# Unread full-array matmuls, reciprocals and key products moved, in the scan of a chunked state recurrence with two dense blocks behind it

## The chip, the cores and the metric

The kernel runs on one core of a Trainium2 chip. The metric is the device time of one execution in microseconds, here the median of several runs. A core has a matmul engine (TensorE, PE in the profile, with weight loads as PEld), a vector engine (DVE), a scalar engine (ACT), GpSimd (POOL) and SyncE (SP), which issues the transfers. Each runs its own list of instructions in order, and they wait for one another by semaphores.

## What is computed

Thirty-two heads (4 batches of 8) of 768 steps with 40 channels go through a recurrence of a 40x40 state. Then two dense blocks follow, on 3072 tokens of 320 channels.

```python
for t in range(S):                       # S = 768, state (B, H, 40, 40)
    y[:, :, t] = np.einsum('bhd,bhde->bhe', rt, state)
    Sa = np.einsum('bhde,bhe->bhd', state, at)
    state_decay = state * wt[:, :, None, :] - np.einsum('bhd,bhe->bhde', Sa, bt)
    state = state_decay + np.einsum('bhd,bhe->bhde', vt, kt)
...
return (a * b @ w_out)                   # a = x @ w_a, b = x @ w_b
...
for e in range(E):                       # E = 4 experts, p normalised
    h = np.maximum(x @ w1[e], 0.0)
    out += p[:, e:e + 1] * (h @ w2[e])
```

## The kernel before

The scan takes the heads in 16 pairs; the second head of a pair lies 64 partitions behind the first. The 768 steps are cut into 12 chunks of 64, and the chunks into two groups of six (`g` = 0 and 1). Within a chunk the recurrence becomes matrix products and the inverse of a 64x64 triangular matrix; between chunks the state is carried by eleven steps.

A turn (`pe_turn_of`, L449, and its like for the other engines) works on two pairs at once: the front part of pair n and the rear part of pair n-1. The order of the instructions in a turn is written out by hand for each engine, with the front and the rear interleaved. There are 17 turns: the first has no rear part, the last no front part. `over_turns` (L918) runs the middle ones in a loop, two turns per iteration.

The front part: products of the scaled keys (`pe_mb`, L232, lines L240 and L245; it waits for the prepared operands, `prep`), transposes of the keys in three groups (`pe_turn_kb`, L249, line L254), then the inverse of the 32x32 diagonal blocks in four levels. Each level is a product (`pe_level_z`, line L297), a mask on DVE (L665), a second product (`pe_level_s`, line L307), an addition and a 32x32 transpose on DVE (L671, L675), for both groups. Two joins (L321, L323) make 64x64 of the 32x32 blocks, and L264, L274 and L286 are further products of the front part.

The rear part: the taps (`pe_tap`, line L337, which waits for the diagonal copies, `tfd`), L351, products against the inverse (L361), eleven steps (`pe_step`, L365), two `ut` products (`pe_ut`, L385, line L397), L408, the r products (L426, L427), and the outputs (L443, L446). A step c makes two products of keys and values (L375), waits for ACT to have copied the state of step c-1 (L566), and adds two products with that state (L382). The two banks of the state take turns. In a turn's list the steps 1 to 6 stand among the levels 1 to 3, the steps 7 to 10 among the joins, the third group of key transposes, L274 and L286; the first `ut` stands ahead of step 6, the second behind L286 and half of the r products.

Meanwhile DVE and POOL prepare the next pair, n+1. DVE makes cumulated decays (L634) and then twelve reciprocals of them, one per chunk (`dve_inverse`, L636, line L641). POOL (`pool_turn_of`, L854) keeps the decays (L840), scales `a` (L826) and the keys in two halves (`pool_kb`, L828, line L833; the first half needs six reciprocals, the second all twelve), and copies the diagonal blocks of pair n behind the last level (`pool_diagonal`, L843, line L850, four copies). Before, the second half of the keys comes behind the diagonal copies.

SP loads in each turn the rows of v, r and v turned, the raw operands of pair n+2 (which wait for `prep`), and stores the outputs of pair n-1. Behind the scan the dense blocks run, with matmuls of 512 and 320 columns over the full array (L1069, L1077 to L1079).

Of the kernel before, what the change touches and what calls it, by code (L numbers as in the profile page):

```python
# [11 lines left out]
P = 128  # L12
# [8 lines left out]
CK = 64  # L21
CN = S // CK
NG = CN // 2
# [14 lines left out]
NP = 3  # L38
# [27 lines left out]
def build(nc, wflat, w2, a2, kb2, rT, vT, vtok, wa, wb, wo, w1, w2e, dp, out):  # L66
# [4 lines left out]
    with top:  # L71
        def sem(name):
            return top.enter_context(nc.semaphore(name))

        def pair_of(name):
            return [sem(f"{name}{p}") for p in range(2)]

        s = dict(
            fill=sem("constants_filled"), zeroed=sem("zeros_filled"), const=sem("const_built"), begun=sem("small_tiles_begun"),
            raw=pair_of("raw_loaded"), vk=pair_of("v_rows_loaded"), rv=sem("r_and_v_loaded"),  # L80
            win=sem("decay_steps"), save=sem("decays_kept"), prep=sem("operands_ready"),
            af=pair_of("front_full"), ae=pair_of("front_free"),
            df=pair_of("back_full"), de=pair_of("back_free"),
            hf=pair_of("level_full"), he=pair_of("level_free"),
            sf=pair_of("state_full"), se=pair_of("state_free"),
            ti=pair_of("inverse_begun"), tt=pair_of("inverse_turned"), tc=pair_of("inverse_columns_begun"),
# [8 lines left out]
        def sb(stack, name, shape, dt=F32):  # L95
            return stack.enter_context(nc.sbuf_tensor(name, shape, dt))
# [4 lines left out]
        ident = sb(top, "ident", [P, P])  # L101
# [4 lines left out]
        ones = sb(scan, "ones", [P, CN * (CK + 1)])  # L106
# [59 lines left out]
        dpool = [psc.enter_context(nc.psum_tensor(f"back{p}", [P, 512], F32)) for p in range(2)]  # L166
# [15 lines left out]
        mm, tr = nc.tensor.matmul, nc.tensor.transpose  # L182

        def eh(h):
            return slice(HB * h, HB * h + D)
# [13 lines left out]
        def chunks(g):  # L199
            return range(g * NG, g * NG + NG)  # L200

        def cut(bank, n, cols, at_=0):
            return bank[:, at_:at_ + n * cols].rearrange("p (c t) -> p c t", t=cols)
# [16 lines left out]
        def d_free(eng, m, use):  # L220
            b, k = use
            eng.wait_ge(s["de"][b], ND[b] * m + k)
# [5 lines left out]
        def d_done(eng, m, use):  # L228
            b, k = use
            eng.wait_ge(s["de"][b], ND[b] * m + k + 1)  # L230
# [123 lines left out]
        def pe_against(pe, m, u, name, part, g):  # L354
# [7 lines left out]
                              start=True, stop=True)  # L362
            last.then_inc(s["df"][use[0]], 1)

        def pe_step(pe, m, u, c):  # L365
            b = c % 2
            if c == 0:
                pe.wait_ge(s["vk"][u], 32 * (m - u) + 64)
                for g in range(2):
                    d_done(pe, m, D_USE["tap"][g])  # L370
            pe.wait_ge(s["se"][b], NS[b] * m + c // 2)
            pe.sem_inc(s["begun"])
            o = sps[b]
            for h in range(2):
                i = mm(o[eh(h), 0:D], kbt[u][:, c, h, :], vu[u][:, h, c, :], start=True, stop=(c == 0))  # L375
            if c:
                if c == 1:
                    d_done(pe, m, D_USE["mct"])
                pe.wait_ge(s["se"][1 - b], NS[1 - b] * m + (c - 1) // 2 + 1)
                pe.sem_inc(s["begun"])  # L380
                for h in range(2):
                    i = mm(o[eh(h), 0:D], mct[:, h, c, :], st[:, c, :], start=False, stop=True)  # L382
            i.then_inc(s["sf"][b], 1)

        def pe_ut(pe, m, g):  # L385
            use = D_USE["ut"][g]
            o = cut(dpool[use[0]], NG, CK)
            if g:
                d_done(pe, m, D_USE["tat"][1])
                pe.wait_ge(s["se"][0], NS[0] * m + 6)  # L390
            else:
                pe.wait_ge(s["se"][0], NS[0] * m + 3)
            d_free(pe, m, use)
            pe.sem_inc(s["begun"])
            for i, c in enumerate(chunks(g)):
                for h in range(2):
                    last = mm(o[eh(h), i, :], st[eh(h), c, :], tat[eh(h), c, :], start=True, stop=True)  # L397
            last.then_inc(s["df"][use[0]], 1)
# [323 lines left out]
        def dve_turn_of(dve, n, u, first, last):  # L722
            m, w = n - 1, 1 - u
            here, back = not last, not first

            def front(f, *a):
                if here:
                    f(dve, n, *a)

            def rear(f, *a):  # L730
                if back:
                    f(dve, m, *a)

            def ahead(f, *a):
                if here:
                    f(dve, n + 1, *a)

            front(dve_begin, 0)
            front(dve_begin, 1)
            front(dve_unit, 0)  # L740
            front(dve_columns, 0)
            front(dve_unit, 1)
            front(dve_columns, 1)
            ahead(dve_clip, w)
            front(dve_level_z, 0, 0)
            front(dve_level_z, 0, 1)
            rear(dve_mct)
            ahead(dve_steps, w, 0)
            front(dve_level_s, 0, 0)
            front(dve_level_t, 0, 0)  # L750
            ahead(dve_steps, w, 1)
            front(dve_level_s, 0, 1)
            front(dve_level_t, 0, 1)
            ahead(dve_steps, w, 2)
            front(dve_level_z, 1, 0)
            front(dve_km, 0)
            front(dve_level_z, 1, 1)
            ahead(dve_steps, w, 3)
            front(dve_level_s, 1, 0)
            front(dve_level_t, 1, 0)  # L760
            ahead(dve_inverse, 0)
            front(dve_level_s, 1, 1)
            front(dve_level_t, 1, 1)
            ahead(dve_inverse, 1)
            front(dve_level_z, 2, 0)
            front(dve_km, 1)
            front(dve_level_z, 2, 1)
            ahead(dve_inverse, 2)
            front(dve_level_s, 2, 0)
            front(dve_level_t, 2, 0)  # L770
            ahead(dve_inverse, 3)
            front(dve_level_s, 2, 1)
            front(dve_level_t, 2, 1)
            ahead(dve_inverse, 4)
            front(dve_level_z, 3, 0)
            ahead(dve_inverse, 5)
            front(dve_level_z, 3, 1)
            ahead(dve_inverse, 6)
            front(dve_level_s, 3, 0)
            front(dve_level_t, 3, 0)  # L780
            rear(dve_ut, 0)
            front(dve_level_s, 3, 1)
            front(dve_level_t, 3, 1)
            for c in range(7, CN):
                ahead(dve_inverse, c)
            if last:
                dve_flag(dve)
            rear(dve_rr, 0, 0)
            rear(dve_rr, 1, 0)
            rear(dve_ut, 1)  # L790
            rear(dve_rr, 0, 1)
            rear(dve_rr, 1, 1)
            rear(dve_y, w, 0)
            rear(dve_y, w, 1)
            if here:
                dve_check(dve, n, u)
# [31 lines left out]
        def pool_kb(pool, m, u, g):  # L828
            pool.wait_ge(s["win"], NWIN * m + 1 + CN // SQ + NG * (g + 1))
            if not (isinstance(m, int) and m < 2):  # L830
                a_full(pool, m - 2, A_USE["turn"][2])
                a_full(pool, m - 2, A_USE["km"][1])
            gt(kb[u][:, grp(g), :, :], rkb[u][:, :, grp(g), :].rearrange("p a c t -> p c a t"),  # L833
               winv[:, grp(g), :].unsqueeze(2).to_broadcast([ER, NG, 2, CK]), ALU.mult).then_inc(s["prep"], 1)
# [8 lines left out]
        def pool_diagonal(pool, n, u):  # L843
            for g in range(2):
                pool.wait_ge(s["he"][g], NH * n + 2 * len(SMALL))
            if not (isinstance(n, int) and n < 2):
                d_full(pool, n - 2, D_USE["pt"][1])
            pool.wait_ge(s["prep"], NP * (n + 1) + 2)
            for b in range(4):
                gt(tf[u][blk(b), :, blk(b % 2)], tc[blk(b), :, :],  # L850
                   ones[blk(b), 0:CN * BK].rearrange("p (c t) -> p c t", t=BK), ALU.mult).then_inc(s["tfd"], 1)
            pool.wait_ge(s["tfd"], 4 * n + 4)

        def pool_turn_of(pool, n, u, first, last):  # L854
            if last:
                return
            pool_keep(pool, n, u)
            pool_at(pool, n + 1, 1 - u)
            pool_kb(pool, n + 1, 1 - u, 0)
            pool_diagonal(pool, n, u)  # L860
            pool_kb(pool, n + 1, 1 - u, 1)

        def sp_raw(sp, m, u, src):
            if not (isinstance(m, int) and m < 2):
# [759 lines left out]
```

## Time and profile before

| what | us |
|---|---|
| median of 3 runs (2174.41 to 2177.52) | 2176.84 |
| profiled execution, whole | 2190.63 |
| its span, first to last instruction | 2188.9 |
| PE busy in the span | 2012.0 |
| DVE busy | 644.7 |
| ACT busy | 523.7 |
| POOL busy | 491.4 |

The rows of the profile are read thus. A busy time is that in which an engine has an instruction under way; for PE the ends of matmuls are modelled, and many small ones overlap. The granted clock is a share of 2.4 GHz: 1.00 is 2.4 GHz and 0.50 is 1.2 GHz, and a mean between them is a mixture over a stretch. The idle time before an instruction is put down to what released it; "issue" means that nothing the profile shows held the engine back. A line is that of the kernel's source, and `x48` are 48 instructions that follow one another. One fp32 matmul stands as two instructions; a transpose on PE stands as one.

### The profile page before, as it was taken

The numbers are of one execution on the slowest core, as the hardware profiler recorded it, in microseconds if no ns is written. First come the engines' busy times: TensorE is split into PE (matmuls) and PEld (weight loads), VectorE is DVE, ScalarE is ACT, GpSimd is POOL, SyncE is SP. The second block draws the span as 40 slices with busy tenths as digits, with TensorE's granted clock in tenths as the row PEclk, the third lists the DMA queues.
The fourth block names the chain that finished last, engine by engine and source line by source line (L and its number), as shares of the span: only waits on it lengthen the run. The fifth ranks groups of instructions, "written<-read, shape, count | busy, mean of one in ns | idle before, by whom it ended". The sixth has DMA issues, their size and how long they took to land.

```text
span 2188.9 us, 76389 instructions
## 1 busy us (share of the span) xinstructions
PE 2012.0 (92%) x33448; PEld 1821.2 (83%) x33448; DVE 644.7 (29%) x1391; ACT 523.7 (24%) x1099; POOL 491.4 (22%) x408
## 2 busy tenths in 40 slices
PE   4988898888898888899699999999999999999998
PEld 3878888778888878788588888888999999999998
DVE  5333333333333333333211111112222222222222
ACT  1212221212212212212242222232123223223221
POOL 3201121201121201121283223242113114114000
PEclk9755555555555555555799999999999999999999
DMA  3111101111101111101230000010001001001000
GB/s 92 29 47 46 47 13 37 47 47 46 42 22 34 47 47 46 47 11 39 89 98 15 15 1 29 0 46 7 1 4 50 1 0 53 0 0 39 24 21 27
DMA packets 64438, 71.50 MB, mean 33 GB/s; under 512 B 31081, under 2 KB 53610, under 8 KB 64170
## 3 DMA queue, kind: packets, MB, share of 16 engines
q1 hardware_dynamic: 64170, 67.25, 11.0%
q8 instruction: 251, 4.11, 0.8%
q14 instruction: 17, 0.14, 0.0%
HBM read 59.36 MB, written 7.87 MB: 31 GB/s over the span
## 4 chain that ended last, share of the span: by engine, by line
PE 90%; issue 6%; ACT 1%; POOL 1%; DVE 1%; DMA 1%; SPq 1%; DVEq 0%; POOLq 0%
PE hps L1069 27%; PE ops L1079 7%; PE ops L1078 7%; PE ops L1077 7%; PE level L307 5%; PE level L297 4%; PE back L361 4%; PE state L375 2%; PE back L397 2%; PE front L274 2%; PE front L264 2%; PE back L337 2%; PE back L443 2%; PE front L286 2%; PE front L240 2%
## 5 line engine op out<-in xcount | busy, mean ns | idle before, releaser
L1069 PE MATMUL hps<-xh,wA 128*128 128x512 f32 x1320 | 350.4, 395 | 18.0 <-ACT xh L1205 11.4
L1069 PEld LDWEIGHTS hps<-xh,wA 128*128 128x128 f32 x1320 | 239.6, 189 | 55.6 <-issue 11.6
L1376 DVE SCALAR_TENSOR_TENSOR hl<-hps,hh 128x512 fp32r<-128x512 f32 x192 | 132.8, 692 | 494.7 <-ACT hh L1248 494.7
L1079 PE MATMUL ops<-wB,hl 128*128 128x320 f32 x768 | 237.3, 309 | 0.0
L1078 PE MATMUL ops<-wB,hh 128*128 128x320 f32 x768 | 237.1, 309 | 0.0
L1077 PE MATMUL ops<-wB,hh 128*128 128x320 f32 x768 | 236.5, 308 | 0.0
L1248 ACT ACTIVATE hh<-hps 128x512 fp32r<-128x512 f32 x192 | 115.0, 599 | 501.6 <-PE hps L1069 501.6
L1069 PE MATMUL hps<-xl,wA 128*128 128x512 f32 x792 | 223.6, 391 | 0.0
L1069 PEld LDWEIGHTS hps<-xl,wA 128*128 128x128 f32 x792 | 149.6, 189 | 33.0
L1451 POOL TENSOR_TENSOR xl<-x,xh 128x1536 fp32r<-128x1536 f32 x23 | 80.8, 3514 | 411.7 <-ACT xh L1210 411.7
L1077 PEld LDWEIGHTS ops<-wB,hh 128*128 128x128 f32 x768 | 144.2, 188 | 6.5
L1078 PEld LDWEIGHTS ops<-wB,hh 128*128 128x128 f32 x768 | 144.2, 188 | 6.5
L307 PE MATMUL level<-zs,tt 32*32 32x16 f32 x6144 | 111.6, 206 | 39.0 <-issue 38.7
L1353 DVE TENSOR_TENSOR ab<-asb,hps 128x512 f32<-128x512 f32 x72 | 49.5, 687 | 329.4 <-ACT asb L1230 329.4
L1458 POOL TENSOR_TENSOR hl<-ab,hh 128x512 fp32r<-128x512 f32 x72 | 93.3, 1296 | 233.4 <-ACT hh L1234 233.0
L1079 PEld LDWEIGHTS ops<-wB,hl 128*128 128x128 f32 x768 | 144.2, 188 | 0.0
L297 PE MATMUL level<-tc,nt 32*32 32x16 f32 x6144 | 106.7, 203 | 37.9 <-issue 36.9
L307 PEld LDWEIGHTS level<-zs,tt 32*32 32x32 f32 x6144 | 94.8, 141 | 55.7 <-issue 48.2
L297 PEld LDWEIGHTS level<-tc,nt 32*32 32x32 f32 x6144 | 90.3, 138 | 56.6 <-issue 50.9
L566 ACT ACTIVATE st<-state,wins 104x40 f32<-104x40 f32 x176 | 51.7, 294 | 254.1 <-PE state L382 190.3
L833 POOL TENSOR_TENSOR kb<-rkb,winv 104x768 f32<-104x768 f32 x34 | 61.4, 1807 | 200.2 <-DVE winv L641 196.7
L641 DVE RECIPROCAL winv<-win 104x64 f32<-104x64 f32 x204 | 98.2, 511 | 0.0
(146 smaller groups left out, 3465.6 us busy)
## 6 DMA issues: line engine op xcount, KB each, us to landing
rkb<-in_kb SPq DMA_DIRECT2D x72, 120.0 KB
raw<-in_w SPq DMA_DIRECT2D x32, 192.0 KB, 2.3
raw<-in_w2e SPq DMA_DIRECT2D x32, 160.0 KB, 2.2
vu<-in_vtok SPq DMA_DIRECT2D x64, 60.0 KB, 2.8
wn<-in_wflat SPq DMA_DIRECT2D x16, 240.0 KB, 5.2
rz<-in_rT SPq DMA_DIRECT2D x32, 120.0 KB
vt<-in_vT SPq DMA_DIRECT2D x32, 120.0 KB
xd<-yt SPq DMA_DIRECT2D x32, 120.0 KB
```

The lines of the kernel that those rows point to most:

```text
L297: last = mm(half[g][blk(b), i * 16:i * 16 + 16], nt[blk(b), c, 0:BK], upper(tc[blk(b), c, :], SMALL[l]), start=True, stop=True)
L307: last = mm(half[g][blk(b), i * 16:i * 16 + 16], tt[blk(b), c, :], zs[blk(b), c, :], start=True, stop=True)
L361: last = mm(o[eh(h), i, :], xr2[u][bh(h), c, part * D:part * D + D], tf[u][bh(h), c, :], start=True, stop=True)
L641: nc.vector.reciprocal(winv[:, c, :], win[:, c, 1:CK + 1]).then_inc(s["win"], 1)
L1069: i = nc.tensor.matmul(hps[:, bank, :], w[:, k, :], (xl if low else xh)[par][:, x, :], start=(q == 0), stop=(q == len(PASSES) - 1))
L1077: nc.tensor.matmul(o, hh[:, f % 4, cols], w[:, 0, :], start=(f == 0), stop=False)
L1078: nc.tensor.matmul(o, hh[:, f % 4, cols], w[:, 1, :], start=False, stop=False)
L1079: i = nc.tensor.matmul(o, hl[:, f % 4, cols], w[:, 0, :], start=False, stop=(f == groups - 1))
L1248: nc.scalar.activation(hh[:, f % 4, :], hps[:, f % 4, :], ACT.Relu).then_inc(d["hh"], 1)
L1376: nc.vector.scalar_tensor_tensor(out=hl[:, f % 4, :], in0=hps[:, f % 4, :], scalar=0.0, in1=hh[:, f % 4, :].bitcast(F32), op0=ALU.max, op1 ...
L1451: nc.gpsimd.tensor_tensor(xl[par][:, :, :], x2[:, :, bass.ds(n * TT, TT)], xh[par][:, :, :].bitcast(F32), ALU.subtract).then_inc(d["xl"], 1)
L1458: nc.gpsimd.tensor_tensor(hl[:, f % 4, :], ab[:, f % 2, :], hh[:, f % 4, :].bitcast(F32), ALU.subtract).then_inc(d["hl"], 1)
```

## The change

It has three parts. A matmul over the whole array (identity times ones, 128 columns) is issued ahead of each step's products and ahead of each `ut` product; it writes columns of the same PSUM bank that nothing reads. On DVE the twelve reciprocals of the next pair are issued in groups of three, two, two, two, two and one between the levels 1 to 3, where they stood one at a time with five behind the last level. On POOL the second half of the next pair's keys is made ahead of the diagonal copies, which therefore wait for all three preparations.

```diff
+        def pe_unread(bank):
+            mm(bank[:, NG * CK:NG * CK + P], ident[:, :], ones[:, 0:P], start=True, stop=True)
...
         def pe_step(pe, m, u, c):
...
             o = sps[b]
+            pe_unread(o)
             for h in range(2):
                 i = mm(o[eh(h), 0:D], kbt[u][:, c, h, :], vu[u][:, h, c, :], start=True, stop=(c == 0))
...
             pe.sem_inc(s["begun"])
+            pe_unread(dpool[use[0]])
             for i, c in enumerate(chunks(g)):
                 for h in range(2):
                     last = mm(o[eh(h), i, :], st[eh(h), c, :], tat[eh(h), c, :], start=True, stop=True)
...
             front(dve_level_t, 1, 0)
-            ahead(dve_inverse, 0)
+            for c in (0, 1, 2):
+                ahead(dve_inverse, c)
             front(dve_level_s, 1, 1)
             front(dve_level_t, 1, 1)
-            ahead(dve_inverse, 1)
+            for c in (3, 4):
+                ahead(dve_inverse, c)
             front(dve_level_z, 2, 0)
             front(dve_km, 1)
             front(dve_level_z, 2, 1)
-            ahead(dve_inverse, 2)
+            for c in (5, 6):
+                ahead(dve_inverse, c)
             front(dve_level_s, 2, 0)
             front(dve_level_t, 2, 0)
-            ahead(dve_inverse, 3)
+            for c in (7, 8):
+                ahead(dve_inverse, c)
             front(dve_level_s, 2, 1)
             front(dve_level_t, 2, 1)
-            ahead(dve_inverse, 4)
+            for c in (9, 10):
+                ahead(dve_inverse, c)
             front(dve_level_z, 3, 0)
-            ahead(dve_inverse, 5)
+            ahead(dve_inverse, 11)
             front(dve_level_z, 3, 1)
-            ahead(dve_inverse, 6)
...
             front(dve_level_t, 3, 1)
-            for c in range(7, CN):
-                ahead(dve_inverse, c)
...
-            pool.wait_ge(s["prep"], NP * (n + 1) + 2)
+            pool.wait_ge(s["prep"], NP * (n + 1) + NP)
...
             pool_kb(pool, n + 1, 1 - u, 0)
+            pool_kb(pool, n + 1, 1 - u, 1)
             pool_diagonal(pool, n, u)
-            pool_kb(pool, n + 1, 1 - u, 1)
```

## Rows read from the trace of the kernel before

**Rows 1.** The page: span, busy times, and 40 equal slices of the span.

```profile
span 2188.9 us, 76389 instructions
...
PE 2012.0 (92%) x33448; PEld 1821.2 (83%) x33448; DVE 644.7 (29%) x1391; ACT 523.7 (24%) x1099; POOL 491.4 (22%) x408
...
PEclk9755555555555555555799999999999999999999
```

**Rows 2.** Windows of three whole turns: length, busy times, granted clock, transfers.

```profile
core 0: us, PE busy (x) PEld busy (x) DVE busy (x) ACT busy (x) POOL busy (x), PEclk, DMA share, GB/s
...
453.90:522.60 68.70, 57.09 (x1724) 52.08 (x1722) 25.98 (x64) 13.61 (x37) 12.93 (x9) 0.60 0.15 41
522.60:588.00 65.40, 59.91 (x1720) 54.96 (x1720) 22.71 (x58) 13.72 (x37) 9.24 (x7) 0.53 0.15 36
588.00:651.40 63.40, 56.75 (x1724) 51.75 (x1720) 26.03 (x64) 13.49 (x37) 12.93 (x9) 0.60 0.16 44
```

**Rows 3.** Windows within the turn from 321.7 and the next one's start.

```profile
324.50:331.30 6.80, 5.22 (x219) 4.73 (x216) 3.82 (x10) 3.22 (x9) 0.00 (x0) 1.00 0.58 138
331.30:343.40 12.10, 9.96 (x358) 8.97 (x357) 5.25 (x15) 1.08 (x3) 1.68 (x1) 0.50 0.34 105
343.40:359.50 16.10, 14.63 (x520) 12.88 (x513) 7.27 (x20) 2.65 (x7) 1.81 (x1) 0.50 0.02 4
359.50:365.50 6.00, 5.44 (x131) 4.51 (x124) 2.71 (x7) 3.10 (x10) 4.83 (x5) 0.50 0.01 3
365.50:372.30 6.80, 6.80 (x132) 6.56 (x129) 0.00 (x0) 2.22 (x7) 0.94 (x1) 0.50 0.02 5
372.30:379.10 6.80, 6.09 (x142) 5.93 (x141) 1.67 (x3) 0.72 (x2) 0.00 (x0) 0.50 0.01 2
379.10:382.50 3.40, 3.40 (x68) 3.28 (x66) 1.12 (x2) 0.00 (x0) 0.00 (x0) 0.50 0.00 0
382.50:385.90 3.40, 1.41 (x48) 1.25 (x44) 2.23 (x4) 0.00 (x0) 1.30 (x1) 1.00 0.13 42
...
392.70:396.10 3.40, 3.40 (x44) 3.23 (x42) 1.06 (x4) 1.93 (x6) 0.00 (x0) 0.50 0.69 203
396.10:403.00 6.90, 4.87 (x273) 4.26 (x271) 4.03 (x11) 1.22 (x4) 0.00 (x0) 0.99 0.50 136
```

**Rows 4.** Timeline of PE: start, length, engine, line, instructions; idle time before.

```profile
324.85 1.88 PE L337 MATMUL back<-xr,tf 64*64 64x80 f32 x48 [0.31 <-issue]
326.66 0.93 PE L254 MATMUL front<-ident,kb 104*128 104x104 f32 x8
...
362.78 0.96 PE L254 MATMUL front<-ident,kb 104*128 104x104 f32 x4
...
391.75 3.47 PE L337 MATMUL back<-xr,tf 64*64 64x80 f32 x48 [0.22 <-issue]
...
1054.08 0.28 PE L382 MATMUL state<-st,mct 104*40 104x40 f32 x4 [0.41 <-ACT st L566]
```

**Rows 5.** Waits from 62.4 to 1041 (us, times, longest), and one on the timeline.

```profile
PE level L307 <- issue: 35.7, 41, 2.6
```

```profile
387.03 1.49 PE L240 MATMUL front<-kb,at 40*64 40x32 f32 x24 [3.12 <-issue]
```

**Rows 6.** Timeline of DVE and POOL in the turn from 321.7.

```profile
343.54 0.26 DVE L671 TENSOR_TENSOR tc<-level,tc 128x96 f32<-128x96 f32 x1 [1.16 <-PE level L307]
...
353.29 0.26 DVE L665 TENSOR_TENSOR zs<-level,zmc 128x96 f32<-128x96 f32 x1 [0.45 <-PE level L297]
...
360.23 2.15 DVE L641 RECIPROCAL winv<-win 104x64 f32<-104x64 f32 x5
373.21 0.56 DVE L705 TENSOR_TENSOR rm<-back,masku 128x384 f32<-128x384 f32 x1 [10.83 <-PE back L427]
...
360.20 4.19 POOL L850 TENSOR_TENSOR tf<-tc,ones 32x384 f32<-32x384 f32 x4 [4.14 <-DVE tc L671]
364.63 1.81 POOL L833 TENSOR_TENSOR kb<-rkb,winv 104x768 f32<-104x768 f32 x1 [0.25 <-POOL tf L850]
```

## The prediction, made before the change was run

> **What bounds the kernel now.** I read four views, from wide to narrow. The page first [rows 1]: TensorE (PE) is busy nearly all of the span, and the row of granted clocks stands at 5 to 7 tenths for the first half of the slices, the scan, and at 9 in the second half, the dense layers, which the change doesn't touch. So the scan is TensorE time, most of it at 1.2 GHz, the lower of the two levels. Then the windows of whole turns [rows 2]: a turn takes some 65 us, and PE is busy for 57 to 60 of them. Then the windows of one turn, the one from 321.7 to 387.0 [rows 3]: the clock is at 2.4 GHz behind the turn's start, falls, stays at 1.2 GHz from 331.3 to 382.5, and rises at 382.5. Last, the waits [rows 5]: where PE stands still in the scan, nothing that the profile shows holds it ("issue"). The group shown, one of several, has 35.7 us of that in 15 turns, and the longest come about the turn's start, right after the clock was high: before 387.03 PE had stood for 3.12 us. So two things bound a turn: the streaming of small matmuls at 1.2 GHz, and stalls in which instructions don't come.
>
> What the clock follows is seen in [rows 3]. Being busy isn't it: from 365.5 to 372.3 PE is busy for 6.80 of 6.80 us and the clock stays at 0.50. The rises come behind the second output product (L443, L446, 128 and 104 rows of the array; 379.1 to 382.5), and behind the 64-row taps (L337) with the eight full-width transposes (L254; 392.7 to 396.1). The level matmuls use 32x32 of the array, the km and state products 40 columns or rows. So I read: matmuls that fill the array carry the clock, narrow ones don't.
>
> The Trainium skill, TensorE: Matmul & The Clock Gate, "What's actually happening", says that the clock is released by how busy TensorE has recently been. By busy time alone the row just named speaks against it. Read so, the unread matmuls would add work to an engine that is busy anyway and move no clock; the sum would then be the first rival's.
>
> **The unread matmuls, price.** Each pe_step issues one (11 a turn, before L375), each pe_ut one (2 a turn, before L397): 13 a turn, in 16 turns. It is a 128x128 fp32 matmul of 128 columns. fp32 matmuls stand in the trace as two records (a level's group has 24 matmuls, 48 records), and the nearest rows are the transposes L254, one record each, 104 columns [rows 4]: four take 0.96 us at 1.2 GHz, 0.24 apiece; eight take 0.93 at 2.4 GHz, 0.12 apiece. Two records: 0.48 and 0.24. I take 0.5 and 0.25 us. Upper end by width, 128/104: 0.59 and 0.30. Lower end: nothing, where the matmul fills a stall for instructions, since such a stall is set by their arrival and not by the array. The stalls before L307 alone are 2.4 us a turn (35.7 in 15 turns) [rows 5], part of them at the turn's start; I let 1.0 us a turn of the price vanish there.
>
> **The unread matmuls, gain.** In the turn shown the steps 6 to 9 and the four transposes of the third group stand between 359.5 and 365.5 us [rows 3]. That stretch gets four full-array matmuls more, beside the transposes. This is the nearest thing to the stretch that raises the clock today (taps and eight transposes), so I put the new rise in its middle, near 363, instead of 382.5. From step 2 to step 6 (343.4 to 359.5) the steps stand 4 us apart with narrow matmuls between them, one unread matmul in each gap; I expect no rise there. From 363 to 382.5 PE is busy for about 18.6 us (16.3 in the three windows from 365.5, and nine tenths of the 2.5 us before). What 2.4 GHz makes of it: the taps L337 take 3.47 us at 1.2 GHz and 1.88 at 2.4 [rows 4], a factor of 0.54; the transposes 0.24 and 0.12 apiece. I take 0.57, as very short matmuls gain less: 18.6 x 0.43 = 8.0 us. Behind step 10 come L286, the r products and L408, all narrow, and I expect the clock to fall there in some turns until the second ut and the outputs raise it again: four fifths of 8.0 is 6.4. With a fast PE the state copies are late next: in the last turn, at 2.4 GHz, a step waits up to 0.41 us for ACT [rows 4]. Three steps at 0.3 take back 0.9. Gain: 5.5 us a turn.
>
> Cost: steps 0 to 7 and the first ut at 1.2 GHz, 9 x 0.5 = 4.5, less the 1.0 that vanishes in stalls, 3.5; four more at 2.4 GHz, 4 x 0.25 = 1.0. Together 4.5 us. Net 5.5 - 4.5 = 1.0 us a turn. In the last turn, which has no front part, the steps wait for ACT anyway; I count it at nothing. 15 turns x 1.0 = 15 us.
>
> **The reciprocals.** Twelve a turn before and after; three, two, two, two, two and one now stand in the gaps of levels 1 to 3, where one or none stood, and the last five no longer run together behind the last level. The DVE is idle in those gaps [rows 6]: before 343.54 it had waited 1.16 us for PE, and two more reciprocals of 0.51 take 1.02. The tightest gap is that before 353.29: 0.45 against one more of 0.51, so the level product behind it may come 0.1 us later. The five that go (2.15 us at 360.23) were followed by a wait of 10.83 us, so nothing is won either. Queued behind a reciprocal that comes too late are the level copies on DVE, and PE waits for those; if PE ran at 2.4 GHz there, the gaps would shrink, and up to 0.5 us in each of five places, 2.5 us a turn, would come to light. I take nothing, because PE stays at 1.2 GHz there in my forecast.
>
> **The keys ahead of the diagonal.** POOL's second kb (1.81 us at 364.63) moves ahead of the four diagonal copies (4.19 us from 360.20) [rows 6]. The copies now wait for all three preparations, the copies are queued behind kb, and the next turn's taps wait for the copies. The last reciprocal comes by about 354.5, so kb ends near 356.5 and the copies start at 360.2 as before. The next turn's first product, which needs kb, starts at 387.03 [rows 5], 20 us after kb's old end at 366.4: nothing is won. SP's loads that wait for the keys stand behind the last output's store in its queue, so they don't start earlier. Should the last reciprocal be late by more than 3.5 us, the copies would slip; their reader, the taps at 391.75 [rows 4], comes 27 us after their end, so the cost is zero then too.
>
> **How the sum stands to the runs.** The profiled execution took 2190.63 us, 1.7 us around a span of 2188.9. The median of the three runs is 2176.84, 13.8 less. The difference of 15 us is taken off the median: 2162 us.
>
> **The rivals.** (a) *No earlier rise.* Four unread matmuls in 6 us don't do what taps and eight transposes do. Then all 13 cost 0.5, less 1.0 hidden: 5.5 x 16 = 88 us, 2265; with 0.59 and nothing hidden, 123 us, 2300. For it: PE is busy for 5.44 of the 6.0 us of that stretch today, four transposes among them, at 0.50. Against it: both rises shown follow stretches that hold matmuls over nearly the full height or width of the array, and this one would hold more of them. It decides by how long the clock is high in addition: at 0.43 us won for each us, some 13 us a turn are needed to pay 4.5 and the waits on ACT. (b) *A late rise*, only at step 10. Won: 13 us x 0.43 x 0.8 - 0.9 = 3.6; paid: 12 x 0.5 - 1.0 + 0.25 = 5.25. That is 1.65 x 15 = 25 us slower, 2202. The skill's same page, "PE-mode transpose", says that transposes don't count as busy for this clock; if that held, it would be this case. The rise behind the eight transposes in [rows 3] leans against it, though the taps share that stretch. (c) *High all through.* Once high, the clock might hold through the steps. From 331.3 to 363 PE is busy for some 28 us (9.96 and 14.63 in two windows of [rows 3], and nine tenths of 3.5); 0.43 of it is 12, less stalls for instructions that grow with the speed. [Rows 2] say how much: turns with a mean clock of 0.53, 0.60 and 0.60 took 65.4, 68.7 and 63.4 us, so a higher clock is often eaten by stalls. I leave 4 to 7 us a turn, with the 1.0 above 75 to 120 us: about 2080. (d) *Nothing to measure*: the stalls eat just what the clock gives, 2177.
>
> **How the numbers follow.** My forecast (2145 to 2172) has 0.46, (a) 0.18, (b) 0.15, (c) 0.13, (d) 0.08. A measurement tells about 0.2% from no change, 4.4 us. Faster: 0.46 + 0.13 = 0.59, slower 0.33, same 0.08. The range from 2100 to 2230 leaves out most of (a) and half of (c).
>
> **What would show it.** Right: the granted clock at 1.0 from about step 7 to the outputs, L274 and L286 near 1.6 us instead of 2.8; L297 and L361 between steps 1 and 5 as before but 0.5 us more from step to step; DVE's waits in the levels shorter, PE's unchanged; turns near 64 us. Wrong: a rise at the outputs as before, turns near 70 (a); a high clock between steps 1 and 5 (c); PE waiting for DVE level copies (the reciprocals weren't free); or PE's stalls at the turn's start moved into the stretch that got the clock.

## The result and the profile after

The changed kernel takes 2272.57 us (2265.55 to 2275.96, 4 runs) against 2177.18 (2174.41 to 2177.86, 4 runs) for the kernel before on the same chip: a ratio of 1.0436, interval 1.041 to 1.0463. It is slower by 95 us where 15 less were forecast. The first rival, no earlier rise of the clock, had stood at 2265. The ratios in this document leave out executions more than 1.5% above the fastest of the same kernel: two of the ten of e10, the traced one among them, and one of the ten of e12.

The page of the changed kernel, to be set beside [rows 1]; the last line is a group of instructions (line, engine, operation, tiles, count, then busy time and mean ns of one, then idle time before):

```profile
span 2270.2 us, 77227 instructions
...
PE 2139.8 (94%) x33864; PEld 1917.8 (84%) x33864; DVE 645.3 (28%) x1391; ACT 526.0 (23%) x1099; POOL 491.5 (22%) x408
...
PEclk9665555555555555555679999999999999999999
...
L367 PE MATMUL state<-ones,ident 128*128 128x128 f32 x352 | 132.2, 477 | 0.4
```

DVE, ACT and POOL are busy as before. PE is busy for 128 us more, and the clocks of the scan still stand at 5 and 6 tenths. In the trace the dense blocks start at 1164.9 us, where they started at 1082.5: all of the loss is in the scan. A trace is of one execution: the one of the kernel before was 13.8 us above the median (2190.63), so the two spans lie only 81 us apart, and the figures per turn below understate the loss by some 0.9 us (13.8 in 16 turns, an estimate).

Windows of 14 turns with a front and a rear part, first of the kernel before, then of the changed one (length, PE, PEld, DVE, ACT, POOL, granted clock, transfers):

```profile
62.40:980.50 918.10, 808.88 (x24080) 740.27 (x24080) 339.42 (x851) 190.42 (x518) 153.35 (x111) 0.58 0.14 38
```

```profile
60.90:1052.30 991.40, 925.18 (x24444) 829.11 (x24444) 339.72 (x851) 191.66 (x518) 153.38 (x111) 0.57 0.13 34
```

A turn went from 65.6 to 70.8 us. PE's busy time in it went from 57.8 to 66.1, its idle time from 7.8 to 4.7. So 8.3 us a turn were paid, less idle time took back 3.1, and the clock gave nothing: 0.58 and 0.57.

Now the stretch in which the new rise was to come. These are windows of one turn of the changed kernel, to be set beside [rows 3]:

```profile
361.20:379.50 18.30, 18.12 (x560) 15.62 (x559) 8.57 (x24) 2.65 (x7) 3.62 (x2) 0.50 0.02 4
379.50:388.30 8.80, 8.80 (x162) 7.45 (x155) 0.66 (x3) 4.18 (x13) 3.95 (x4) 0.50 0.01 2
388.30:395.90 7.60, 7.60 (x140) 7.22 (x140) 0.30 (x1) 1.44 (x3) 0.00 (x0) 0.50 0.01 2
395.90:402.70 6.80, 6.09 (x128) 5.71 (x126) 1.85 (x4) 0.54 (x1) 0.00 (x0) 0.50 0.01 2
402.70:406.40 3.70, 3.70 (x72) 3.58 (x70) 1.20 (x3) 0.00 (x0) 0.00 (x0) 0.50 0.02 4
406.40:409.80 3.40, 0.99 (x34) 0.83 (x30) 1.68 (x3) 0.00 (x0) 1.72 (x1) 1.00 0.20 66
```

The second line holds the steps 6 to 9 with their four unread matmuls and the four transposes. PE is busy for every one of its 8.80 us, and the clock is 0.50 there and in all that follows until the outputs are under way. The rise at 406.4 comes where it came before. The timeline of PE in the second window (start, length, line, instructions); the last line is from the kernel before:

```profile
380.67 1.49 PE L321 MATMUL level<-tc,nt 32*32 32x32 f32 x48
382.09 0.80 PE L367 MATMUL state<-ones,ident 128*128 128x128 f32 x2
382.81 0.36 PE L380 MATMUL state<-vu,kbt 128*40 128x40 f32 x4
382.97 0.34 PE L387 MATMUL state<-st,mct 104*40 104x40 f32 x4
383.24 0.96 PE L254 MATMUL front<-ident,kb 104*128 104x104 f32 x4
...
387.59 2.79 PE L274 MATMUL front<-ident,at 40*64 40x40 f32 x48
...
365.94 2.79 PE L274 MATMUL front<-ident,at 40*64 40x40 f32 x48
```

From the start of an unread matmul to the next instruction 0.72 us pass (382.09 to 382.81), and L274, which comes right behind step 9, takes 2.79 us, as before. It does so in each of the 14 turns of the window, before and after the change.

### The profile page after: what moved, and what is told of

It reads as the page before. It is cut to its first block, busy times and chain, and to the rows that moved or that the text cites. A ratio compares the mean times of both kernels' runs of the same rounds, so it can differ in the third digit from the quotient of the medians.

```text
span 2270.2 us, 77227 instructions
## 1 busy us (share of the span) xinstructions
PE 2139.8 (94%) x33864; PEld 1917.8 (84%) x33864; DVE 645.3 (28%) x1391; ACT 526.0 (23%) x1099; POOL 491.5 (22%) x408
## 4 chain that ended last, share of the span: by engine, by line
PE 92%; issue 4%; POOL 1%; DVE 1%; DMA 1%; ACT 1%; SPq 1%; DVEq 0%; POOLq 0%; ACTq 0%
PE hps L1077 26%; PE ops L1087 7%; PE ops L1086 7%; PE ops L1085 7%; PE state L367 5%; PE level L307 4%; PE level L297 4%; PE back L361 4%; PE state L380 2%; PE front L264 2%; PE back L403 2%; PE front L274 2%; PE back L337 2%; PE front L286 2%; PE back L449 2%
## 5 line engine op out<-in xcount | busy, mean ns | idle before, releaser
L367 PE MATMUL state<-ones,ident 128*128 128x128 f32 x352 | 132.2, 477 | 0.4
L307 PE MATMUL level<-zs,tt 32*32 32x16 f32 x6144 | 108.7, 207 | 18.3 <-issue 17.7
L307 PEld LDWEIGHTS level<-zs,tt 32*32 32x32 f32 x6144 | 93.5, 144 | 32.4 <-issue 25.1
L297 PE MATMUL level<-tc,nt 32*32 32x16 f32 x6144 | 101.9, 204 | 5.1 <-issue 4.4
L297 PEld LDWEIGHTS level<-tc,nt 32*32 32x32 f32 x6144 | 88.4, 139 | 20.6 <-issue 13.8
L848 POOL TENSOR_TENSOR wins<-win,ones 104x780 f32<-104x780 f32 x16 | 29.4, 1839 | 336.2 <-DVE yt L718 336.1
```

The source lines that it names most:

```text
L297: last = mm(half[g][blk(b), i * 16:i * 16 + 16], nt[blk(b), c, 0:BK], upper(tc[blk(b), c, :], SMALL[l]), start=True, stop=True)
L307: last = mm(half[g][blk(b), i * 16:i * 16 + 16], tt[blk(b), c, :], zs[blk(b), c, :], start=True, stop=True)
L367: mm(bank[:, NG * CK:NG * CK + P], ident[:, :], ones[:, 0:P], start=True, stop=True)
```

## The experiments

Each ratio is to the kernel before, run beside it on the same chip, with its 95% interval. The expectations of e1 to e4 in us had a kernel before of 2177 us in mind; on their chip it took 2191.26, so they are read here as ratios. The unread matmuls are `U` in the table, their shape as array rows x array columns, moving columns.

| run | what it has | ratio | interval |
|---|---|---|---|
| the change | 13 U of 128x128, 128; both moves | 1.0436 | 1.041 to 1.0463 |
| e1_dense_data | the same with key data as operands | 1.0407 | 1.0371 to 1.0443 |
| e2_unread_only | the U of the change, no moves | 1.0400 | 1.0366 to 1.0433 |
| e3_order_only | the moves, no U | 1.0006 | 0.9991 to 1.0021 |
| e4_tiny_unread | 13 U of 32x32, 16; both moves | 1.0139 | 1.0108 to 1.0171 |
| e7_weights_few_columns | 13 U of 128x128, 16; both moves | 1.0279 | 1.0257 to 1.0300 |
| e5_two_wide_step9 | two U of 512 columns at step 9 | 1.0042 | 1.0018 to 1.0066 |
| e8_two_wide_step7 | two U of 512 columns at step 7 | 1.0008 | 0.9992 to 1.0024 |
| e6_wide_every_step | one U of 512 columns at each step | 1.0008 | 0.9981 to 1.0035 |
| e9_wide_every_step_order | the same, with the moves | 1.0063 | 1.0036 to 1.0090 |
| e10_wide_from_step3 | U of 512 columns at steps 3 to 10 | 1.0018 | 0.9982 to 1.0053 |
| e11_half_wide_from_step3 | U of 256 columns at steps 3 to 10 | 1.0391 | 1.0349 to 1.0433 |
| e12_wide_from_step3_order | 512 columns at steps 3 to 10, moves | 1.0001 | 0.9975 to 1.0026 |

**The three parts apart.**

```diff
 e2: the kernel before, with pe_unread defined as in the change
+            pe_unread(o)                       # in pe_step, and in pe_ut
 e3: the changed kernel
-            pe_unread(o)
-            pe_unread(dpool[use[0]])
```

> The kernel before with the unread matmuls alone; reciprocals and key products stand as before. If the whole loss comes from the unread matmuls: 2265 to 2280, as the changed kernel. If moving the reciprocals or the keys costs part of it: 2200 to 2260.

> The kernel before with the reciprocals and the key products moved, no unread matmuls. If these moves are free, as the idle gaps of DVE and POOL say: 2172 to 2182. If a level copy comes late behind a reciprocal: 0.5 us or more in each of 15 turns, over 2185. If they bring something by themselves: under 2170.

The moves alone: 1.0006. The unread matmuls alone: 1.0400, the whole loss within the intervals. So reciprocals and keys cost nothing here, as the prediction had it. The DVE of the changed kernel shows why; these rows answer [rows 6] (idle time before an instruction in brackets):

```profile
359.98 1.33 DVE L647 RECIPROCAL winv<-win 104x64 f32<-104x64 f32 x3
362.06 0.26 DVE L677 TENSOR_TENSOR tc<-level,tc 128x96 f32<-128x96 f32 x1 [0.74 <-PE level L307]
...
364.00 0.26 DVE L671 TENSOR_TENSOR zs<-level,zmc 128x96 f32<-128x96 f32 x1 [0.42 <-PE level L297]
...
372.61 0.26 DVE L671 TENSOR_TENSOR zs<-level,zmc 128x96 f32<-128x96 f32 x1 [0.40 <-PE level L297]
```

Behind every group of reciprocals of this turn DVE still waits for PE. POOL, in the same turn:

```profile
373.40 1.81 POOL L841 TENSOR_TENSOR kb<-rkb,winv 104x768 f32<-104x768 f32 x1 [4.10 <-DVE winv L647]
380.21 4.18 POOL L858 TENSOR_TENSOR tf<-tc,ones 32x384 f32<-32x384 f32 x4 [5.00 <-DVE tc L677]
```

The second half of the keys is done 5.0 us before the diagonal copies can start.

**Is it the data?**

```diff
-            mm(bank[:, NG * CK:NG * CK + P], ident[:, :], ones[:, 0:P], start=True, stop=True)
+            k_ = kbt[u][:, :, :, :].rearrange("p c h e -> p (c h e)")
+            mm(bank[:, NG * CK:NG * CK + P], k_[:, 0:P], k_[:, 2 * P:3 * P], start=True, stop=True)
```

> The changed kernel, but the 13 unread matmuls of a turn take keys of the pair as both operands, dense numbers, in place of identity and ones. Same shape, same count, same length. Theory D (what identity and ones lack is data: an array fed with zeros and ones doesn't count for the clock): the granted clock rises by step 9, some 20 us ahead of the turn's outputs, the turn falls from 71 to 63 to 66 us, the median to 2140 to 2200. Theory S (single full-array matmuls several us apart are too little whatever they hold): the clock rises only at the outputs as in the changed kernel, 2265 to 2280.

1.0407, and the windows of its 14 turns:

```profile
61.00:1060.40 999.40, 926.47 (x24446) 828.37 (x24446) 339.59 (x851) 191.79 (x518) 153.36 (x111) 0.57 0.13 34
```

The mean clock is 0.57 with data as with identity and ones, and L274 takes 2.79 us in all 14 turns. Theory D falls: what the array is fed with doesn't matter here.

**What of a small unread matmul costs what?** The next two cut it, with the same instructions in the same order.

```diff
 e4:
-            mm(bank[:, NG * CK:NG * CK + P], ident[:, :], ones[:, 0:P], start=True, stop=True)
+            mm(bank[0:BK, NG * CK:NG * CK + 16], ident[0:BK, 0:BK], ones[0:BK, 0:16], start=True, stop=True)
 e7:
+            mm(bank[:, NG * CK:NG * CK + 16], ident[:, :], ones[:, 0:16], start=True, stop=True)
```

> The changed kernel with each unread matmul cut to 32x32 of the array and 16 columns: the same number of instructions, waits and order, hardly any array time. If the loss is array time (0.72 us from the start of an unread matmul to the next instruction, 13 a turn): 2175 to 2190. If it is the instructions themselves (52 more a turn to be fetched, in the order they stand in): 2230 to 2275.

> The changed kernel with each unread matmul cut from 128 to 16 columns, over the same 128x128 weights. The changed kernel's 0.72 us from an unread matmul to the next instruction is more than my 0.5. If that is the loading of 128 columns of weights twice, which nothing hides: still 0.45 us or more each, ratio to before 1.025 to 1.04. If it is the streaming of columns: near the tiny ones, ratio 1.012 to 1.02.

Timeline of PE, e4, the matmul ahead of step 10:

```profile
374.59 0.28 PE L367 MATMUL state<-ones,ident 32*32 32x16 f32 x2
374.81 0.36 PE L380 MATMUL state<-vu,kbt 128*40 128x40 f32 x4
```

Timeline of PE and its weight loads (PEld), e7, the same place:

```profile
382.01 0.61 PE L367 MATMUL state<-ones,ident 128*128 128x16 f32 x2
382.01 0.50 PEld L367 LDWEIGHTS state<-ones,ident 128*128 128x128 f32 x2
382.55 0.36 PE L380 MATMUL state<-vu,kbt 128*40 128x40 f32 x4
```

0.22 us for the tiny one, 0.54 with 128x128 weights and 16 columns (in 0.50 of them weights are loaded), 0.72 with 128 columns. The weight loads of L367 in the changed kernel, in the form minimum/median/maximum in ns:

```profile
L367 PEld LDWEIGHTS state<-ones,ident x352: 186/288/337, 72.4 to 1137.1; 128*128 128x128 f32 x176
```

In e4 the ratio lies between the two that I had expected: even with hardly any array time each costs something, 2.0 us a turn for 13, with PE idle as long as before. In e7 it lies where weight loading was to put it. Of the loss, some 1.4 percentage points are there already with the tiny ones (four more instructions each in the stream: two loads and two records of a matmul), 1.4 more come with the full weights, and 1.3 to 1.6 with the 128 columns. The part that was meant to work on the clock is about a third.

The Trainium skill (TensorE: Matmul & The Clock Gate, "The mechanism") says that a weight load overlaps running matmuls only in other row groups, and in the same section that one may also go ahead of them into a background weight buffer. An unread matmul takes all rows. That no load is hidden there is not what the traces show: in e5 below, where two unread matmuls of 512 columns follow one another, loads of the full array run while they stream, without a gap in PE's busy time from 305.10 to 308.60 us:

```profile
306.14 0.34 PEld L376 LDWEIGHTS state<-ones,ident 128*128 128x128 f32 x1 [0.52 <-issue]
```

What the rows show is less: a lone matmul with 16 columns has next to no streaming beside its two loads, and it takes hardly longer than they do.

**Can unread matmuls raise the clock at all, and what is it worth?** A step may overwrite its whole bank before its own first product, which allows 512 columns per weight load.

```diff
 e5, in pe_step (e8 with c == 7):
+            if c == 9:
+                for _ in range(2):
+                    mm(o[:, :], ident[:, :], ones[:, 0:512], start=True, stop=True)
 e6:
+            mm(o[:, :], ident[:, :], ones[:, 0:512], start=True, stop=True)
```

> The kernel before, with two unread matmuls of 512 columns ahead of step 9 and none elsewhere: about 3.6 us of unbroken full-array streaming at 1.2 GHz right ahead of L274 and L286. Theory A (what counts is unbroken streaming; the small unread matmuls stood apart and half of their time was weight load): the clock rises by the end of L274, L286 and the r products run at 2.4 GHz (L286 near 1.6 us instead of 2.8), a turn wins 3 to 6 us and pays 3.6: ratio to before 0.98 to 1.01. Theory N (unread identity and ones raise no clock in this place, whatever their length): no rise before the outputs, 3.6 us more in 16 turns, ratio 1.025 to 1.03.

> As the kernel with two wide unread matmuls at step 9, but ahead of step 7, some 4 us earlier in the turn, with the transposes, two steps and the second join between them and L274. Theory A: the clock rises about step 8; whether it holds through L274 and L286 shows what holds it: ratio 0.98 to 1.02. Theory N: ratio 1.025 to 1.03, no rise.

> The kernel before, with one unread matmul of 512 columns ahead of each step, about 1.8 us at 1.2 GHz and 0.9 at 2.4. It asks what a turn takes when the clock is high through the steps. Theory A: the clock stays at 2.4 GHz through most of a turn; 11 x 0.9 = 10 us are paid, and a turn of 66 us with 56 us at 1.2 GHz would win 20 us or more if PE were all that bounds it: ratio 0.92 to 0.98. Theory F (at 2.4 GHz the stalls for instructions take the gain): the clock is high, but PE's idle time grows from 8 to over 14 us a turn, ratio 0.98 to 1.05. Theory N: the clock stays low, 11 x 1.8 = 20 us a turn, ratio near 1.14.

Timeline of PE, e5:

```profile
303.70 1.49 PE L323 MATMUL level<-z,tt 32*32 32x32 f32 x48
305.12 3.58 PE L376 MATMUL state<-ones,ident 128*128 128x512 f32 x4
308.64 0.28 PE L378 MATMUL state<-vu,kbt 128*40 128x40 f32 x4
308.74 0.25 PE L385 MATMUL state<-st,mct 104*40 104x40 f32 x4
308.92 1.59 PE L274 MATMUL front<-ident,at 40*64 40x40 f32 x48
```

And its windows there:

```profile
296.00:305.10 9.10, 8.67 (x264) 7.63 (x255) 4.63 (x12) 3.38 (x11) 3.95 (x4) 0.50 0.01 4
305.10:308.60 3.50, 3.50 (x8) 1.18 (x4) 0.00 (x0) 0.79 (x3) 1.80 (x1) 0.53 0.02 5
308.60:316.00 7.40, 6.69 (x224) 6.41 (x223) 1.65 (x3) 1.62 (x4) 0.00 (x0) 0.95 0.01 2
316.00:322.90 6.90, 6.90 (x153) 6.71 (x149) 1.67 (x3) 0.54 (x1) 0.00 (x0) 0.56 0.02 5
```

Theory A fits: behind 3.5 us of unbroken wide streaming, with identity and ones, the clock is at 2.4 GHz, and L274 takes 1.59 us for 2.79. It falls again some 7 us later among the narrow products. That is so in 12 of the 14 turns (L274 takes 1.59 to 1.88 us); in the other two L274 still takes 2.79. e5 pays 3.5 us a turn and comes out at 1.0042. e8, the same 4 us earlier, comes out at 1.0008; L274 is fast in all 14 turns, but in the turn shown the clock is down again for L286 (in the kernel before 42 of its instructions take 2.47 us):

```profile
428.80 3.78 PE L376 MATMUL state<-ones,ident 128*128 128x512 f32 x4
...
435.27 1.60 PE L274 MATMUL front<-ident,at 40*64 40x40 f32 x48
...
437.08 2.41 PE L286 MATMUL front<-vu,km 64*64 64x40 f32 x42
```

e6, timeline of PE about the rise, at 345, of the same instructions before and behind it:

```profile
329.35 2.08 PE L376 MATMUL state<-ones,ident 128*128 128x512 f32 x2
...
334.79 2.08 PE L376 MATMUL state<-ones,ident 128*128 128x512 f32 x2
336.80 0.36 PE L378 MATMUL state<-vu,kbt 128*40 128x40 f32 x4
...
337.99 1.50 PE L361 MATMUL back<-tf,xr 64*40 64x64 f32 x24
...
345.23 1.12 PE L376 MATMUL state<-ones,ident 128*128 128x512 f32 x2
346.29 0.28 PE L378 MATMUL state<-vu,kbt 128*40 128x40 f32 x4
...
347.14 0.87 PE L361 MATMUL back<-tf,xr 64*40 64x64 f32 x24
```

Windows of the same turn on either side of the rise, and then of its 14 turns:

```profile
329.30:344.50 15.20, 15.20 (x350) 9.96 (x344) 5.25 (x15) 1.37 (x4) 1.67 (x1) 0.50 0.02 3
344.50:364.00 19.50, 19.50 (x581) 13.21 (x578) 6.46 (x18) 6.84 (x20) 7.58 (x6) 1.00 0.02 4
...
59.70:963.40 903.70, 832.06 (x24388) 637.05 (x24388) 339.42 (x851) 191.59 (x518) 153.46 (x111) 0.79 0.15 38
```

The mean clock is 0.79 for 0.58, and the time is the same, 1.0008. Here the wide matmuls stand apart, 5.4 us from one to the next (329.35 to 334.79) with narrow products between them, and the clock rises all the same. A turn takes 64.6 us in the trace, an execution 10 us below the median (2182.61 for 2192.70), with 59.4 busy and 5.1 idle. An unread matmul costs 2.01 us at 1.2 GHz (334.79 to 336.80) and 1.06 at 2.4 (345.23 to 346.29). In the trace about 3 of a turn's 11 stand at 1.2 GHz: 3 x 2.01 + 8 x 1.06 = 14.5 us paid. Without a gain PE would be busy for 57.8 + 14.5 = 72.3; it is 59.4, so the clock gives 13 us. Neither account that I had set for this run came: theory A had won 20 us and paid 10, and theory F, in whose range the ratio lies, had wanted longer stalls, which got shorter.

**Fewer, and narrower.** The same at the steps 3 to 10 only (e10), with 256 columns (e11), and with the moves (e9 is e6 with the moves, e12 is e10 with them).

```diff
 e10, e12:
+            if c >= 3:
+                mm(o[:, :], ident[:, :], ones[:, 0:512], start=True, stop=True)
 e11:
+            if c >= 3:
+                mm(o[:, 0:256], ident[:, :], ones[:, 0:256], start=True, stop=True)
```

> Unread matmuls of 512 columns ahead of the steps 3 to 10 alone. With one ahead of every step the clock came up only about 26 to 43 us into a turn, so the first three were paid at 1.2 GHz, 2.0 us each, without a return. If the later ones raise the clock by themselves: 4 to 6 us a turn won, ratio to before 0.955 to 0.98, the high clock still over 30 us a turn. If the first three are needed to bring it up: the rise comes 5 us or more later, ratio 0.98 to 1.01.

> As the kernel with 512 columns from step 3 on, with 256 columns. It brackets how much each must stream: 128 columns raised nothing, 512 did. If 256 hold the clock: about half the price, ratio to before 0.95 to 0.98. If not: no earlier rise, 8 x 1.1 us a turn less what stalls hide, ratio 1.03 to 1.05.

> One unread matmul of 512 columns ahead of every step, with the reciprocals and key products moved as in the change. With the clock high through the steps (37 of 65 us a turn without the moves) the moves could weigh otherwise than at 1.2 GHz, where they were worth nothing. If a reciprocal in a shorter gap holds up the level copies: 1 to 2.5 us a turn, ratio to before 1.01 to 1.02. If the keys or the last reciprocals were late at 2.4 GHz: ratio under 0.995. If neither: 1.00, as without the moves.

> As the kernel with 512 columns from step 3 on, with the reciprocals and the key products moved. Moves free: within 0.3% of that kernel. A level copy held up at 2.4 GHz: 0.5 to 1.5% slower than it. Something gained at 2.4 GHz: 0.5% or more faster.

Windows of 14 turns, e11 and then e12:

```profile
59.80:1027.20 967.40, 879.46 (x24304) 755.28 (x24304) 339.04 (x851) 191.40 (x518) 153.41 (x111) 0.61 0.14 36
```

```profile
60.80:973.40 912.60, 822.00 (x24304) 660.70 (x24304) 335.31 (x851) 191.84 (x518) 153.51 (x111) 0.73 0.14 37
```

With 256 columns the ratio is 1.0391 and the mean clock 0.61: paid, and little raised, though the trace is of the fastest of four executions (2247.95 for a median of 2270.46). L274 runs at 2.4 GHz in 5 of its 14 turns.

With 512 columns from step 3 on it does so in all 14, with the moves and without, so the first three aren't needed for a rise. Yet the 4 to 6 us a turn that I had set for that case didn't come: e10 is at 1.0018, in the range of the other case. With fewer wide matmuls the clock is high for less of the time: its mean is 0.70 in e10's trace and 0.73 in e12's, 0.79 in e6's.

The moves stay within the intervals on e10 (e12, 1.0001). On e6 they cost some 0.5% (e9, 1.0063; the intervals lie just apart). It isn't a late level copy: in e9's trace PE never waits for DVE in the levels, and it is idle for 5.2 us a turn, as in e6. The mean clock is 0.77 there; why it is lower is open. None of the versions is faster than the kernel before.

## Why the prediction was wrong

**The step that failed** is the gain: "I put the new rise in its middle, near 363, instead of 382.5". It was to bring 5.5 us a turn, and it brought nothing: four unread matmuls of 128 columns beside four transposes raise no clock, 0.50 for 0.50. The mistake was in what I took from [rows 3]. Both stretches before a rise hold matmuls over many rows of the array, and I read from that that matmuls that fill the array carry the clock and narrow ones don't. The kernel before spoke against this twice. The output products ahead of the one rise have the same shape on the array as the step products, which I had counted as narrow; both are 128 rows by 40 columns (groups of the kernel before from 343 to 382, all of it at 0.50; the rise at 382.5 comes behind the outputs, L443):

```profile
L375 PE MATMUL state<-vu,kbt 128*40 128x40 f32 x36 | 3.5, 277 | 0.6 <-issue 0.6
...
L443 PE MATMUL back<-rm,kbt 128*40 128x64 f32 x24 | 2.4, 315 | 0.0
```

And, as I had written myself, four transposes were in the new stretch already, at 0.50.

What the runs show in its place: with the same 128x128 of the array, the rise came or failed with the number of columns that each unread matmul streamed. L274 runs at 2.4 GHz in none of 14 turns with 128 columns (the change, and e1 with data in them), in 5 with 256 (e11), and in all 14 with 512 (e6, e10, e12); two of 512 in a row do it in 12 (e5) or 14 (e8). That they stand apart isn't what kept the change's from it, since e6's do too. Why that is so stays open.

**The weights of the cases.** Rival (a) was this case, with 0.18; its time, 2265, is 8 us off. Its 5.5 us a turn measured 5.2 in the traces, and 6.0 by the medians (95.4 us in 16 turns). It deserved more: the forecast needed a rise that no row showed, and had to repay 4.5 us a turn first. By the forecast's own terms a rise was worth 1.0 us a turn, and no rise cost 5.5; between such ends the sign hung on the rise alone. Rival (a)'s two terms were both too small, and that they made up for one another was luck:

- the price: 0.5 us at 1.2 GHz was forecast with 0.59 as the upper end, 0.72 measured. The row I scaled from, the transposes, has one weight load per matmul in a run of four, and an unread matmul stands alone between matmuls of other shapes (0.54 us of the 0.72 with 16 columns, e7);
- what stalls hide: 1.0 us a turn was forecast, 3.1 measured. L307's idle time put down to "issue" fell from the 35.7 us in 41 places of [rows 5] to the line below in the changed kernel, in 15 turns as well, and L297's from 34.2 to 2.6 us; L351's rose from 2.5 to 15.3:

```profile
PE level L307 <- issue: 15.2, 14, 2.3
```

**The gain per us of high clock was right.** The factor 0.57 was L337's 0.54 with an allowance; L274 measured 1.59 for 2.79 (0.57, e5), L361 0.87 for 1.50 (0.58, e6). That the clock falls again behind step 10 was right too where it had risen (0.56 from 316.0 in e5).

**Busy time as the reason.** By the sentence of the Trainium skill (TensorE: Matmul & The Clock Gate, "What's actually happening") that recent busy time sets the clock, as the prediction read it, the unread matmuls would change no clock, and the time would be rival (a)'s; that is near the time that came. The trace still speaks against busy time as the reason: PE was busy for 8.80 of 8.80 us at 0.50, and in e5 it was busy for 8.67 of 9.10 us at 0.50 before the two wide matmuls, behind which the clock rose without there having been much idle time to fill.

**Right:** reciprocals and keys at nothing (1.0006); DVE's waits in the levels shorter (for L297 and L307 together 259.7 us in 15 turns before, 218.3 after), with PE waiting for DVE there in neither kernel. Rival (c), a high clock through the steps, would not have come at about 2080 in this way: e6 has most of it, and its price eats the gain. That stalls for instructions would grow with the clock was wrong there; they fell from 7.8 to 5.1 us a turn, probably because instructions arrive while a wide matmul runs; no run took that apart.

**Open.** What it is in the wide matmuls that the clock rises behind was not taken apart, nor whether the transposes count. Nor was a place looked for where PE waits anyway and unread work would be free. The stalls put down to "issue" are that only in part: with 128 columns 3.1 of the 8.3 us paid came out of them, with the tiny ones nothing (e4, idle for 8.0 us a turn).

## What to carry to other kernels

Work added to raise an engine's clock must repay itself within the stretch that it raises, so write down first what it costs if nothing rises; here that was 5 us a turn against 1 us of hoped gain. When a cause is read from the stretches before an event, look for stretches that have the same feature without the event, and weigh the forecast by them. Price an isolated matmul with its weight load: at 1.2 GHz three quarters of PE's time for a 128-column one were there with 16 columns (0.54 of 0.72 us).

## What was not expected of the hardware

- A lone 128x128 fp32 matmul takes 0.54 us of PE with 16 columns, 0.72 with 128 and 2.01 with 512, at 1.2 GHz, and 1.06 with 512 at 2.4 GHz. Four times the columns of the change cost less than three times as much, and only with these the clock rose in most turns.
- A 32x32 matmul with 16 columns among other shapes still costs 0.15 us (2.0 us a turn in 13, e4), where the 32x32 matmuls of a level follow one another every 0.035 us (24 of them, 48 records, in 0.84).
- Raising the mean clock from 0.58 to 0.79 with unread work left the time where it was (e6, 1.0008).
